# Attention mixed in by blocks of two pairs, and the second tile's last parts placed behind the next group's first sums

**Profiler page.** The page is one execution under the profiler, slowest core; times in us unless marked ns, Lnnn a source line. Parts: engine busy times, 40 slices in busy tenths (PEclk is TensorE's granted clock), DMA queues, the critical chain, the costliest instruction groups (busy, mean ns, idle before and its releaser), DMA issues.

```text
span 854.7 us, 13225 instructions
## 1 busy us (share of the span) xinstructions
PE 838.0 (98%) x5020; PEld 717.1 (84%) x5020; DVE 438.9 (51%) x706; ACT 412.5 (48%) x864; POOL 252.1 (29%) x425
## 2 busy tenths in 40 slices
PE   8899999999999999999999999999999999999998
PEld 5889877887787877788888889898889898899896
DVE  5575555526563466623111565556665556655554
ACT  5676443435433444423343654555644555644533
POOL 4674255404652056604344130006030006000000
PEclk9999999999999999999999999999999999999999
DMA  8753254304433064113312462432552422623401
GB/s 297 246 187 106 77 172 158 126 1 161 167 127 127 13 215 151 75 56 142 136 50 104 167 234 87 138 122 86 207 200 87 172 88 87 240 92 102 158 1 74
DMA packets 40382, 111.80 MB, mean 131 GB/s; under 512 B 3840, under 2 KB 6784, under 8 KB 37248
## 3 DMA queue, kind: packets, MB, share of 16 engines
q1 hardware_dynamic: 40320, 110.97, 37.2%
HBM read 86.84 MB, written 24.12 MB: 130 GB/s over the span
## 4 chain that ended last, share of the span: by engine, by line
PE 90%; DVE 4%; ACT 3%; issue 2%; DMA 0%; POOL 0%; ACTq 0%; DVEq 0%; SPq 0%
PE h_ps L636 23%; PE y_ps L653 22%; PE h_ps L700 19%; PE y_ps L721 14%; PE st_ps L721 7%; PE st_ps L571 2%; PE st_ps L554 2%; ACT probs L813 1%; DVE h L1218 1%; PE st_ps L560 1%; DVE probs L1075 1%; ACT angles L951 0%; ACT g L967 0%; DVE angles L1212 0%; ACT angles L939 0%
## 5 line engine op out<-in xcount | busy, mean ns | idle before, releaser
L653 PE MATMUL y_ps<-g_both,w_down 128*128 128x512 f32 (+1 forms) x960 | 212.8, 372 | 0.2 <-DVE g_both L1155 0.2
L653 PEld LDWEIGHTS y_ps<-g_both,w_down 128*128 128x128 f32 x960 | 168.3, 190 | 32.8 <-issue 2.8
L700 PE MATMUL h_ps<-xc,mixed 128*128 128x384 f32 x1008 | 181.4, 336 | 5.3 <-ACT h L921 4.1
L636 PE MATMUL h_ps<-x_hi,w_up 128*128 128x512 f32 (+1 forms) x640 | 185.4, 374 | 0.0
L700 PEld LDWEIGHTS h_ps<-xc,mixed 128*128 128x128 f32 x1008 | 176.3, 188 | 9.0 <-issue 4.4
L495 POOL COPY probsT<-probs 32x128 f32<-32x128 f32 x336 | 118.4, 352 | 166.9 <-DVE probs L1064 92.1
L721 PE MATMUL y_ps<-w_down,g 128*128 128x512 f32 x576 | 139.3, 390 | 0.0
L1155 DVE TENSOR_TENSOR g_both<-g_raw,g_both 128x512 fp32r<-128x512 f32 (+1 forms) x80 | 58.4, 730 | 148.5 <-ACT g_both L853 148.5
L636 PEld LDWEIGHTS h_ps<-x_hi,w_up 128*128 128x128 f32 x640 | 114.5, 189 | 22.0 <-issue 2.8
L721 PEld LDWEIGHTS y_ps<-w_down,g 128*128 128x128 f32 x576 | 107.8, 188 | 21.6
L636 PE MATMUL h_ps<-x_lo,w_up 128*128 128x512 f32 (+1 forms) x320 | 118.2, 369 | 0.0
(11 more groups left out here) (90 smaller groups left out, 749.0 us busy)
## 6 DMA issues: line engine op xcount, KB each, us to landing
mixed<-mixed_w SPq DMA_DIRECT2D x24, 1792.0 KB, 7.3
mixed_w<-stage SPq DMA_DIRECT2D x56, 256.0 KB, 2.1
qk_sb<-qk SPq DMA_DIRECT2D x36, 288.0 KB, 3.7
v_sb<-values SPq DMA_DIRECT2D x36, 256.0 KB, 4.0
w_raw<-w_in SPq DMA_DIRECT2D x32, 256.0 KB, 3.1
w_raw<-w_out SPq DMA_DIRECT2D x32, 256.0 KB, 3.3
x<-layer_out SPq DMA_DIRECT2D x3, 1536.0 KB, 11.5
layer_out<-y_out SPq DMA_DIRECT2D x4, 1024.0 KB, 5.0
```

The source lines that it names most:

```text
L636: mm = pe.matmul(h_ps[:, j % 2, 0:width], w_up[:, j, w, cols], x[:, kt, 0:width], start=kt == 0 and a == 0, stop=kt == KT - 1 and a == 2)
L653: mm = pe.matmul(y_ps[m // 2][:, m % 2, 0:width], w_down[:, j, w, cols], g_both[:, r, g, 0:width], start=j == 0 and a == 0, stop=j == FT - ...
L700: mm = pe.matmul(h_ps[:, e % 2, 0:HALF], mixed[q % 2][:, e, w, kt], xc[:, e, x, kt], start=e in OPENS and kt == 0 and a == 0, stop=kt == K ...
```

**Timings so far.**

| What | us |
|---|---|
| Median of 3 runs (857.79 to 857.86) | 857.85 |
| The profiled execution | 856.49 |
| Its span | 854.7 |
| TensorE busy | 838.0 (98%) |
| VectorE busy | 438.9 (51%) |
| ScalarE busy | 412.5 (48%) |
| GpSimd busy | 252.1 (29%) |

**Task.**

```python
scores = scale * np.matmul(q, k.transpose(0, 1, 3, 2))
rel = pos[:, None] - pos[None, :]
mask = (rel >= 0) & (rel < 64)
scores = np.where(mask, scores, -1000000000.0)
attn = np.exp(scores - np.max(scores, axis=-1, keepdims=True))
attn = attn / (np.sum(attn, axis=-1, keepdims=True) + 1e-09)
x = np.matmul(attn, v)               # -> (2304, 512) after a transpose
h = x @ w_in1;  x = np.maximum(0.01 * h, h) @ w_out1
h = x @ w_in2;  out = (h * np.cos(h)) @ w_out2
```

**Patch.** In attention, for chunks 2 to 4, two pairs form a unit. Unit u has its two pairs' scores at step 22u and its two pairs' values at step 22u + 34, each as one block on TensorE; the last pair is now transposed by VectorE and GpSimd too, into two buffers in turn. Loads of queries, keys and values are issued two units ahead, the weight sums have other slots, and two stage buffers instead of three. In the second layer the hi and lo part of tile f = 0 of group q-1 are done in window q: the hi part after the copy of P1, the lo part after the addition of P6. Copies out of banks stand behind the sums where they stood between them, and the refill's P6 stands later.

```diff
 MIX_SUMS = 6
-MIX_HI = {8: (P1, P6), 14: (P2,), 19: (P7,), 24: (P5,), 26: (P4,), 31: (P3,)}
-MIX_LO = {10: (P1, P6), 16: (P2,), 21: (P7,), 26: (P5,), 28: (P4,), 33: (P3,)}
-STAGES = 3
+MIX_HI = {8: (P1,), 12: (P6,), 16: (P2,), 21: (P7,), 25: (P5,), 29: (P4,), 33: (P3,)}
+MIX_LO = {10: (P1,), 14: (P6,), 18: (P2,), 23: (P7,), 27: (P5,), 31: (P4,), 35: (P3,)}
+STAGES = 2
+UNIT = 22
+UNIT_VALUES = 34
 ON_DVE = 4
 QRING = 4
 VRING = 4
...
 def by_blocks(c, p):
-    return c >= 2 and p < PAIRS - 1
+    return c >= 2
...
-        stage_places = (AT_STAGE, AT_STAGE + 8 * KH * P, AT_WRAW + 12 * DM)
-        stage = [at(f"stage{k}", place, [P, 2, KH, P], F32R) for k, place in enumerate(stage_places)]
+        stage = [at(f"stage{k}", AT_STAGE + 8 * KH * P * k, [P, 2, KH, P], F32R) for k in range(STAGES)]
+        probsT2 = [probsT, at("probsT1", AT_WRAW + 12 * DM, [P, 4 * P])]
...
+            def store_step(c, k):
+
+                i, slot = mix_slot(c, k // STEP, k % STEP)
+                for e in MIX_LO.get(slot, ()):
+                    store_mixed(i, e)
+                    if e == P3 and i + 1 < FP:
+                        load_pair(i + 1)
+
+            def load_qk_of_two(c, u):
+
+                c, u = c + u // (PAIRS // 2), u % (PAIRS // 2)
+                if c < N1:
+                    load_qk(pair(c, 2 * u))
+                    load_qk(pair(c, 2 * u + 1))
+
...
-                    load_qk(pair(c, p))
-                    load_v(pair(c, p))
-                    if c == 2 and p == 0:
-                        load_pair(0)
-                    if p >= 2:
-                        store_pair(c, p - 2)
-                    elif c > 2:
-                        store_pair(c - 1, PAIRS + p - 2)
-                    if p == 1:
-                        load_mask(c)
-                    if p == 3:
+                for k in range(2 * KT * FT):
+                    for u in range(PAIRS // 2):
+                        if k == UNIT * u + 2:
+                            load_qk_of_two(c, u + 2)
+                        if k == UNIT * u + UNIT_VALUES + 2:
+                            load_v_of_two(c, u + 2)
+                    if k // STEP < PAIRS:
+                        store_step(c, k)
+                    if k == 2 * STEP:
                         store_y(c - 2)
-            store_pair(N1 - 1, PAIRS - 2)
-            store_pair(N1 - 1, PAIRS - 1)
+                    if k == PAIRS * STEP and c + 1 < N1:
+                        load_mask(c + 1)
             load_x2(0)
             for t in range(WSTAGES2):
                 load_down(t)
...
@@ -487,9 +506,9 @@
                 g = pair(c, p)
                 pool.wait_ge(blocks_done, blocks_before(c, p) + 1)
-                pool.wait_ge(pv_done, g)
+                pool.wait_ge(pv_done, g if p == 0 else g - 1)
                 source = probs[:, (p + 2) % PRING, :].rearrange("q (t k) -> q t k", t=4)
-                target = probsT[:].rearrange("k (t q) -> k t q", t=4)
+                target = probsT2[p % 2][:].rearrange("k (t q) -> k t q", t=4)
                 for i in range(4):
                     for j in range(4):
                         last = pool.tensor_copy(target[32 * j:32 * j + 32, :, 32 * i:32 * i + 32],
@@ -528,7 +547,7 @@
             for u in range(2 * FT):
                 split_half(u)
             for c in range(2, N1):
-                for p in range(PAIRS - 1):
+                for p in range(PAIRS):
                     move_blocks(c, p)
             sum_x(0)
             for j in range(1, FT - LEAD):
...
-            def value_tiles(g, st):
+            def value_tiles(g, st, c0=PAIR, blocks=probsT):
                 v = v_sb[:, g % VRING, :]
                 for i in range(2):
                     for a in range(2):
                         for h in range(2):
                             v0 = P * (2 * i + a) + D * h
                             k0 = P * (2 * h + i) + TILE * a
-                            o0 = PAIR + P * i + TILE * a
+                            o0 = c0 + P * i + TILE * a
                             mm = pe.matmul(st[D * h:D * h + D, 0, o0:o0 + TILE], v[:, v0:v0 + D],
-                                           probsT[:, k0:k0 + TILE], start=True, stop=True)
+                                           blocks[:, k0:k0 + TILE], start=True, stop=True)
                 mm.then_inc(pv_done, 1)
+
...
+            def scores_of_two(c, u):
+                p = 2 * u
+                for k in (p, p + 1):
+                    pe.wait_ge(qk_in[k % QRING], 16 * (2 * c + k // QRING))
+                pe.wait_ge(scores_read, pair(c, p))
+                pe.wait_ge(o_copied, pair(c, max(p - 2, 0)) - PAIRS0)
+                if p == 0:
+                    pe.wait_ge(probsT_done, tensor_before(c, 0))
+                for k in (p, p + 1):
+                    score_tiles(k, st_ps, PAIR * (k % 2))
+
+            def values_of_two(c, u):
+                p = 2 * u
+                pe.wait_ge(scores_read, pair(c, min(p + 4, PAIRS)))
+                pe.wait_ge(o_copied, pair(c, p) - PAIRS0)
+                for k in (p, p + 1):
+                    pe.wait_ge(moved, blocks_before(c, k) + 1)
+                    pe.wait_ge(v_in[k % VRING], 16 * (2 * c + k // VRING))
+                    value_tiles(k, st_ps, PAIR * (k % 2), probsT2[k % 2])
...
             def attention(c, k):
                 p, r = k // STEP, k % STEP
+                if c >= 2:
+                    for u in range(PAIRS // 2):
+                        if k == UNIT * u:
+                            scores_of_two(c, u)
+                        if k == UNIT * u + UNIT_VALUES:
+                            values_of_two(c, u)
+                    return
                 if r == 0 and p <= PAIRS:
                     if p >= 2:
                         values(c, p - 2)
...
@@ -824,13 +870,19 @@
                 p, r = k // STEP, k % STEP
                 if r == 4 and 1 <= p < PAIRS and not by_blocks(c, p - 1):
                     copy_transposed(c, p - 1, st_ps)
-                if r == 4 and p < PAIRS:
+                if c < 2 and r == 4 and p < PAIRS:
                     exps(c, p)
+                if c >= 2:
+                    for u in range(PAIRS // 2):
+                        if k == UNIT * u + 4:
+                            exps(c, 2 * u)
+                        if k == UNIT * u + 9:
+                            exps(c, 2 * u + 1)
                 i, slot = mix_slot(c, p, r)
                 if p < PAIRS:
                     for e in MIX_HI.get(slot, ()):
                         mixed_hi(i, e)
-                if k == PAIRS * STEP + 4:
+                if c < 2 and k == PAIRS * STEP + 4:
                     copy_transposed(c, PAIRS - 1, st_ps)
...
@@ -983,24 +1035,25 @@
                 c, i = divmod(q, FP)
                 refill = i == FP - 1 and c + 1 < N2
                 copy_p1(q)
+                if q >= 1:
+                    g2_hi(q - 1, 0)
+                if refill:
+                    xc_hi(c + 1, P1)
+                copy_h11(q)
                 if c > 0 and i == 1:
                     copy_y2(c - 1, 0)
                     copy_y2(c - 1, 2)
+                    copy_y2(c - 1, 4)
                 if q == 1:
                     copy_layer1(0)
                     copy_layer1(1)
-                if refill:
-                    xc_hi(c + 1, P1)
-                    xc_hi(c + 1, P6)
-                copy_h11(q)
-                if c > 0 and i == 1:
-                    copy_y2(c - 1, 4)
                 if q == 0:
                     down2_hi(13)
                 if q == 1:
                     down2_hi(14)
                     down2_hi(15)
                 if refill:
+                    xc_hi(c + 1, P6)
                     xc_hi(c + 1, P2)
                     xc_hi(c + 1, P7)
                     xc_hi(c + 1, P5)
@@ -1015,7 +1068,6 @@
                 sine(q, 0)
                 if refill:
                     xc_hi(c + 1, P3)
-                g2_hi(q, 0)
             def first_x_block(kt):
                 act.wait_ge(pv_done, kt + 1)
@@ -1041,6 +1093,7 @@
                 chunk(n, n + 1 < N1)
             for q in range(GROUPS):
                 window(q)
+            g2_hi(GROUPS - 1, 0)
             for m in range(0, YB, 2):
                 copy_y2(N2 - 1, m)
...
-            def scale_mask(c, p, st):
+            def scale_mask(c, p, st, c0=0):
                 g = pair(c, p)
                 if p == 0:
                     dve.wait_ge(mask_in, 16 * (c + 1))
-                dve.wait_ge(scores_done, g + 1)
+                dve.wait_ge(scores_done, pair(c, p | 1) + 1 if c >= 2 else g + 1)
                 if not is_first(c):
                     place_free(c, p)
                 t = 0 if is_first(c) else 2 * (p % 2)
                 seen = bass.AP(tensor=mask_sb, offset=P * t, ap=[[WIDE, P], [0, 2], [1, PAIR]])
                 dve.scalar_tensor_tensor(out=probs[:, p % PRING, :].rearrange("p (h k) -> p h k", h=2),
```

(97 more changed lines are left out.)

**Effect.** New time over old: 0.990, so faster.

The changed kernel takes 848.38 us (median of 4, 848.17 to 850.4) against 857.82 us before (median of 4, 857.72 to 857.86): ratio 0.990, 95% interval 0.9883 to 0.9917. The forecast was 850.0 us with 847.5 to 853.5. The profiled execution took 848.54 us, its span is 846.5 us against 854.7 us.

What follows compares the result with a forecast made beforehand. The prediction took TensorE, busy for 98% of the span, as the bound. It summed 2.8 us (attention), 4.5 us (second-layer waits) and 0.5 us (restarts) to 7.8 us off 857.85, so 850.0 us, range 847.5 to 853.5.

Steps and rivals of the forecast that it cites:

- A block costs 0.24 us beyond its own work: Attention, TensorE: large matmuls restart slower after each small-matmul block; two blocks fewer per chunk save 2 x 0.24 us.
- the transposes: Attention, TensorE: the last pair's transposes leave its chain, saving 0.44 us per chunk.
- No new wait in the attention: Attention: GpSimd's block moves get about two units' distance, so no new wait; two stage buffers stay off the chain.
- After the refills the wait should go wholly: Second layer, two windows after a refill: copy of P1 ahead of the hi part removes TensorE's wait, 1.19 us at the second.
- the expected 4.5 us: Second layer: of TensorE's 5.3 us of waits for ScalarE's copy and VectorE's first addition, 4.5 us should go.
- Window 1: Second layer: VectorE still ends the cosine product and a bank copy late, so about 0.8 us of wait stays.
- the sum of 7.8 us: Whole kernel: 2.8 us from attention, 4.5 us from second-layer waits and 0.5 us from restarts of the matmul stream.

**Why the prediction was right in its number and wrong in two of its terms.**

**The main cause of the gain is that the attention's small matmuls come in fewer and longer groups.** With the attention changed alone the kernel took 849.97 us against 856.28, 6.3 us off; with the second layer's order changed alone it took 855.26 us, 1.0 us off. A chunk of attention went from 99.58 to 97.47 us in TensorE's chain.

**"A block costs 0.24 us beyond its own work": mis-sized.** The prediction counted 0.24 us, the slower restart of the large matmuls, for each of two blocks fewer per chunk, and 0.44 us for the transposes: 0.9 us a chunk, 2.8 us in all. It took the small matmuls themselves for a fixed price. They are not: 16 values take 0.61 us and 32 take 1.08 us, 16 scores 0.60 us and 32 take 1.03 us. So 16 more cost 0.43 to 0.47 us, and 0.14 to 0.17 us of each first 16 is a cost of entry. Before, a chunk had 16 groups of one kind (8 of scores, 8 of values, two of them side by side in six of its ten blocks), after it has 8, each a block. That is 8 x 0.15 = 1.2 us; with two restarts fewer (0.5 us) and the transposes (0.44 us) it makes 2.1 us a chunk, as measured, and 6.4 us for three. The run with the second pair's values 4 steps later, 12 blocks more and no other work, took 854.07 us against 849.12, and its chunk was longer by 1.49 us: 0.37 us for each block. The gain is thus made of both parts, the restart and the entry, and the prediction had one. The transposes' share, and that a group directly behind one of the other kind pays the entry too, are read from the chain and were not changed alone; why there is an entry cost stays open.

**"No new wait in the attention": right.** No wait of TensorE lies in the attention of chunks 2 to 4. Two stage buffers instead of three do make ScalarE wait, 10 times and 10.0 us in all between 80 and 377 us, off the chain.

**"After the refills the wait should go wholly": failed.** The prediction saw the copy of P1 held up behind a hi part and took that part away from in front of it. The copy did come on time, but VectorE's addition, the next to be needed, was held up just as long. The waits for ScalarE fell from 4.1 us to none and those for VectorE rose from 1.2 to 4.0 us. Beside GpSimd's lo parts VectorE's operations take 2.6 us instead of 0.96 us; three of them stood ahead of the addition. With GpSimd's lo parts of the refills cut to 8 columns, they took 0.96 us, the refill waits vanished and the kernel took 843.92 us against 849.12. This is the lost part of the expected 4.5 us. From the refill group's first product to the last product of the group behind it the chain takes 24.9 us in both kernels where the clock stays up, so the refills gave nothing. The same new order with the old attention had the same waits.

In some executions the new order also lost time to the clock. Before, TensorE waited twice behind the first refill, 1.2 and 0.4 us with 6 matmuls between; now it waits once, 1.80 us. In three of the four profiles with that single wait the granted clock then fell to the 1.2 GHz level, and the 24 matmuls behind it took 5.97 to 6.02 us instead of 4.41 us. In the two profiles with the divided wait it stayed at 1.00. Why it fell in three and not in the fourth is not shown.

The trace of the kernel before showed the same thing in small: ScalarE's hi part started at 592.48 us behind a product of VectorE of 2.02 us, which takes 0.95 us elsewhere. The prediction read who ended last and did not ask why that engine was late.

```profile
590.42 2.02 DVE L1218 TENSOR_TENSOR h<-h,angles 128x768 f32<-128x768 f32 x1 [0.51 <-ACT angles L951]
```

By the Trainium skill, page "SBUF — State Buffer", section "Who interferes with whom", a VectorE instruction with two SBUF inputs contends with a GpSimd instruction that reads SBUF, and one with at most one SBUF input (outside the two-port modes) does not. The trace agrees: the products, angle operations and lo parts with both inputs in SBUF went from 0.96 to 2.6 us, while the additions with one input in PSUM took 0.56 us with GpSimd at work, as without.

**P6's late place made that contention longer.** With the refill's hi part of P6 put back ahead of the copy of the third product and all else changed, the kernel took 846.05 us, 3.1 us less than with P6 late. Of this 1.8 us stands in the chain of the second layer; the rest is not tied to P6's place, as the kernel with P6 late also had the lower mean clocks in these executions (0.996 to 0.998 against 0.998 to 1.0). VectorE's first angle operation comes 0.3 us later there, so GpSimd's fourth part gets ahead of it; GpSimd later rests 2.51 us, and in this rest VectorE's operations take 0.95 and 0.96 us. Which engine is first is decided by 0.1 to 0.2 us here; that the same place would win in a kernel with other durations is not shown.

**Window 1: right, and a little more than counted.** TensorE's wait there fell from 1.7 + 0.4 us to 0.4 us (0.8 us were expected to stay). From the second layer's first product to that of window 2 the chain takes 29.10 us instead of 30.96.

**Why the number came out right.** Largely luck. The attention gave 6.3 us instead of 2.8, and the second layer 2.0 us of chain instead of 5.0 (1.9 of them in window 1), of which a fallen clock took up to 1.6 us back: the sum of 7.8 us was right through two errors of opposite sign. The 9.4 us between 857.82 and 848.38 us also holds a part that belongs to neither. The kernel before took about 855.0, 856.3 or 857.9 us, where the mean granted clock was 1.0, 0.998 or 0.996. The four executions behind 857.82 us have times near the last of these, while the changed kernel's were at 0.998 in three of four. Measured again, the same two kernels were 7.2 us apart (856.34 and 849.12), with more low clocks in the changed kernel's executions. With both at 0.998 they are 7.9 us apart (856.3 and 848.4), and that is nearest to what the change itself does.

**What to carry to other kernels.**

Small matmuls mixed into a stream of large ones have a price per block besides their price per matmul; compare the time of a block of 16 with one of 32 before costing a change in their number. When the wait that ends last is removed, look up the engine that comes second in the same place, and ask why it is late: here an operation at twice its usual time pointed at another engine, not at the queue it stood in. Whether GpSimd gets a rest in a stretch can matter as much as the order of the work on ScalarE. And compare executions at equal mean granted clock before small differences are put down to a change.

**What the runs showed of the hardware.**

- In this stream the first 16 small matmuls of a group take 0.60 to 0.61 us and 16 more of the same kind directly behind them 0.43 to 0.47 us. The large matmuls behind a block take 0.22 to 0.27 us longer than elsewhere.
- Two alternating engines: VectorE's operation of 0.96 us and GpSimd's of 1.85 us both take about 2.6 us when they follow on each other without a rest.
- After the same wait of 1.8 us behind the first refill, the granted clock fell to the 1.2 GHz level for some microseconds in three of four profiles and stayed at 1.00 in the fourth; 24 product matmuls took 5.97 to 6.02 us in the three and 4.41 us in the fourth. Behind the same wait at the second refill it stayed at 1.00 in all four. What decides it stays open.
- The first 40 us differ between executions: over 30 to 40 us, behind a wait of TensorE of 2.8 us that all profiles have, the granted clock was 1.00, 0.83 or 0.66. The `h_ps x24` piece at the beginning of the second chunk started at 83.4, 84.2 to 84.6, and 86.0 us in them, but at 86.1 us in the profile with P6 put back, where the clock was 0.83 and that wait ended more than 1 us later than in the others. Among executions of one kernel the times spread over about 3 us.
